# First layer of a linear-attention, two-layer expert kernel: tiles of 384 tokens, rows as output, the first expert begun with slots known a tile early

## The edit

The first layer goes through six tiles of 384 tokens, which no longer coincide with batches; the attention of batches 1, 2 and 3 lies in tiles 0, 2 and 3. `output` swaps its operands, so that rows come out. The logits are 24 products with sums on VectorE for a tile, over rows of the tile before. The gate is one Sigmoid on ScalarE instead of Exp there and two steps on VectorE. The first expert's slots are read after the routing of the first five tiles, inside the last tile, where its weights are also loaded and split and its rows gathered; the last tile is routed while that expert runs. Should the last tile bring it new tokens within its capacity, the list names it once more. The last chunk of an expert's result (64 slots) takes 16 instead of 24 products.

The core of the diff, of 1,845 lines (shapes and sites, the gate on ScalarE, the logits on VectorE, then `output` and the order of the work on TensorE):

```diff
-    HALF = S // 2
+    T = 3 * P
+    TILES = N // T
...
+        ATTENDED = {0: 1, 2: 2, 3: 3}
+            for at_, kinds_ in enumerate((("pre",), ("A",), ("B",), ("E", "K"), ("Q",), ("C",), ("D0",), ("D1",))):
+                place_ = 8 * p_ + at_
+                ATTENTION.setdefault((place_ // 3, place_ % 3), []).extend((kind_, p_) for kind_ in kinds_)
+        FIRST_GATHER = (8, 0)
+        FIRST_SPLITS = {(4, 2): ("w1", 0), (5, 2): ("w2", 0), (6, 2): ("w1", 1), (7, 2): ("w2", 1),
+                        (8, 2): ("w1", 2), (9, 2): ("w2", 2), (10, 2): ("w1", 3), (11, 2): ("w2", 3)}
...
 -                    act.activation(act_buf[:, f % 2, :], gate_ps[:, 0:HALF], ACT.Exp, scale=-1.0).then_inc(gate_exped, 1)
+                    act.activation(h_act[:, s, :], gate_ps[:, 0:T], ACT.Sigmoid).then_inc(gate_opened, 1)
...
 +                dve.scalar_tensor_tensor(out=product_buf[:, x % 2, :], in0=row_buf[:, g, :], scalar=1.0, in1=wr_all[:, :, e], op0=ALU.mult,
+                                         op1=ALU.mult, accum_out=logit[:, g, e:e + 1]).then_inc(logit_set, 1)
...
 -                    pe.matmul(ps, wo_hi[:, f, cols], h_hi[:, s, :], start=f == 0, stop=False)
-                    pe.matmul(ps, wo_hi[:, f, cols], h_lo[:, s, :], start=False, stop=False)
-                    pe.matmul(ps, wo_lo[:, f, cols], h_hi[:, s, :], start=False, stop=f == FC - 1).then_inc(out_summed, 1)
+                    pe.matmul(ps, h_hi[:, s, tokens], wo_hi[:, f, :], start=f == 0, stop=False)
+                    pe.matmul(ps, h_hi[:, s, tokens], wo_lo[:, f, :], start=False, stop=False)
+                    pe.matmul(ps, h_lo[:, s, tokens], wo_hi[:, f, :], start=False, stop=f == FC - 1).then_inc(out_summed, 1)
...
 +            for u in range(TILES):
+                tile(u)
+                for c in range(KC):
+                    if u < LAST:
+                        x_of(u + 1, c)
+                    else:
+                        turn_rows(0, 2 * c), turn_rows(0, 2 * c + 1)
+                    if c % 2:
+                        output(u, FC - LAG + c // 2)
+            hidden(0, True)
+            result(0, 0, lambda f: rank_sums(LAST) if f == 4 else None)
+            result(0, 1, lambda f: counts() if f == 2 else None)
+            result(0, 2)
+            result(0, 3)
             pe.wait_ge(list_ready, 2)
```

More of the change, by code:

```diff
@@ new lines, in linear_attention_moe_moe @@
+        MAIN = SLOTS - REST
+        hid_hi, hid_lo_rest, hid_lo = hid[:, :, 0:SLOTS], hid[:, :, SLOTS:SLOTS + REST], hid[:, :, SLOTS + REST:2 * SLOTS]
+        hid_both_rest = hid[:, :, MAIN:SLOTS + REST]
+        with ExitStack() as tiles_x:
+            x_hi = sb("x_hi", [P, KC, T], F32R, tiles_x)
+            x_lo = sb("x_lo", [P, KC, T], F32R, tiles_x)
+        xd_lo = sb("xd_lo", [P, KC, SLOTS], F32R)
+        pad = sb("pad_x", [P, 2 * KC * T - KC * SLOTS])
+        with ExitStack() as turned:
+            q_T = sb("q_T", [P, KC, 2 * T], F32, turned)
@@ new lines, in linear_attention_moe_moe @@
+        xr_buf = sb("xr_buf", [G, GB, D])
+        with ExitStack() as kqv:
+            k_buf = sb("k_buf", [G, 2, J, DH], F32, kqv)
+            q_buf = sb("q_buf", [G, 2, J, 2, DH], F32, kqv)
+            v_buf = sb("v_buf", [G, 2, J, DH + 1], F32, kqv)
+        xd_hi = sb("xd_hi", [P, KC, SLOTS], F32R)
+        pad = sb("pad_kqv", [P, 3 * 2 * J * DH + 2 * J * (DH + 1) - KC * SLOTS])
+        with ExitStack() as first_v:
+            v1_buf = sb("v1_buf", [G, 2, J, DH + 1], F32, first_v)
+            v2_buf = sb("v2_buf", [G, 2, J, DH + 1], F32, first_v)
@@ L77, in linear_attention_moe_moe @@
+        wr_all = sb("wr_all", [P, D, E])
+        with ExitStack() as first_k:
+            k1_buf = sb("k1_buf", [G, 2, J, DH], F32, first_k)
+        row_buf = sb("row_buf", [P, TC, D])
+        kv_bd = sb("kv_bd", [P, 2, PAIRS, P])
         ident = sb("ident", [P, P])
-        wr_sb = sb("wr_sb", [P, KC, E])
-        before = sb("before", [G, G], BF16)
-        ones = sb("ones", [G, G], BF16)
+        before = sb("before", [P, P], BF16)
+        ones = sb("ones", [P, P], BF16)
         zeros = sb("zeros", [G, P])
@@ L168, in linear_attention_moe_moe @@
         q_loaded = [sem(f"q_loaded{i}") for i in range(PAIRS)]
-        v_loaded = [sem(f"v_loaded{i}") for i in range(2)]
+        v_loaded = [sem(f"v_loaded{i}") for i in range(PAIRS)]
         k_parted, k_max_turned, k_maxed, k_max_spread = (sem(x) for x in ("k_parted", "k_max_turned", "k_maxed", "k_max_spread"))
@@ L174, in linear_attention_moe_moe @@
         q_normed, q_turned, qT_ready = sem("q_normed"), sem("q_turned"), sem("qT_ready")
[L175 removed]
+        raw_loaded = [sem(f"raw_loaded{i}") for i in range(3 * WP)]
         piece_hi, wg_lo_set, wv_lo_set, wo_lo_set = sem("piece_hi"), sem("wg_lo_set"), sem("wv_lo_set"), sem("wo_lo_set")
@@ L379, in _, with load_ahead @@
+            def load_ahead(b):
+                load_q(b, 0), load_k(b, 0), load_v(b, 0), load_q(b, 1)
+            load_rest(1)
+            load_ahead(2)
+            store_rows(0)
+            store_rows(1)
+            load_rest(2)
+            load_ahead(3)
+            store_rows(2)
+            load_rest(3)
+            store_rows(3)
+            store_rows(4)
             w1_src = w1.rearrange("e (c p) n -> e p c n", p=P)
@@ L407, in _ @@
-            sp.wait_ge(list_ready, 2)
-            n = sp.value_load(n_more[0:1, 0:1], min_val=1, max_val=E - 1)
+                load_piece2(e0, "w2", j)
+                if j == 2:
+                    fetch_first(e0)
+            sp.wait_ge(filled, 64)
+            for s in range(2):
+                sp.wait_ge(gathered[s], 16 * GH)
+            store_rows(LAST)
+            sp.wait_ge(list_ready, 2)
+            n = sp.value_load(n_more[0:1, 0:1], min_val=1, max_val=E)
+            e1 = sp.value_load(expert_list[0:1, 1:2], min_val=0, max_val=E - 1)
@@ L417, in _ @@
                     load_piece2(e, "w2", j)
+                e = sp.value_load(expert_list[0:1, bass.ds(i + 2, 1)], min_val=0, max_val=E - 1)
+                sp.wait_ge(h1_summed, UNITS * i + 2 * UNITS)
+                for j in range(PIECES2):
+                    load_piece2(e, "w1", j)
         @block.gpsimd
@@ new lines, in gather, with site @@
+            def gather():
+                for g in range(GB):
+                    pool.indirect_dma_start(xr_buf[:, g, :], None, rows_dram[:, :],
+                                            bass.IndirectOffsetOnAxis(ap=in_slots[:, g, 0:1], axis=0)
+                                            ).then_inc(gathered[g // GH], 16)
+            def site(u, f, m):
+                if u in ATTENDED:
+                    for kind, p in ATTENTION.get((f, m), []):
+                        attend(ATTENDED[u], kind, p)
+                if u:
+                    for kind, g in ROUTING.get((f, m), []):
+                        if kind == "W":
+                            scatter_slots(u - 1, g)
+                if u == LAST and (f, m) == FIRST_GATHER:
+                    for g in range(TC):
+                        pool.wait_ge(row_stored[g], 16 * LAST)
+                    pool.wait_ge(x_summed, KC * TILES)
+                    pool.wait_ge(first_fetched, 32)
+                    gather()
@@ L462, in split_piece @@
+                    site(u, f, 2)
+                    if u == 0:
+                        for n in pieces_at(f):
+                            split_piece(n)
             def split_piece(n):
@@ new lines, in attend @@
+                    ps = bank_of(kind, b, p)[:, 0:js * G].rearrange("d (j g) -> d j g", j=js)
+                    for lo, hi, at, u in runs(b):
+                        if u >= 2:
+                            act.wait_ge(x_summed, KC * (u - 2) + p + 1)
+                        dst = q_T[:, p, at:at + J * (hi - lo)].rearrange("d (g j) -> d j g", j=J)
+                        copy = act.activation(dst[:, js * m:js * (m + 1), :], ps[:, :, lo:hi], ACT.Copy)
+                    copy.then_inc(qT_ready, 1)
@@ L573, in split_piece, with rows_out @@
                 act.activation(hi, raw, ACT.Copy).then_inc(piece_hi, 1)
-            def x2_copy(u, c):
-                act.wait_ge(out_summed, KC * (FC * u + FC - 1) + c + 1)
-                act.activation(x2_T[:, c, :], acc_ps[c][:, 0:HALF], ACT.Copy).then_inc(x2_set, 1)
-            def tile(u, site, before=True):
+            def rows_out(u):
+                for g in range(TC):
+                    act.wait_ge(out_summed, TC * (FC * u + FC - 1) + g + 1)
+                    if u:
+                        act.wait_ge(row_stored[g], 16 * u)
+                        act.wait_ge(logit_set, E * (TC * (u - 1) + g + 1))
+                    act.activation(row_buf[:, g, :], acc_ps[g][:, :], ACT.Copy).then_inc(row_copied, 1)
@@ new lines, in site @@
+            def site(u, f, m):
+                if u in ATTENDED:
+                    for kind, p in ATTENTION.get((f, m), []):
+                        attend(ATTENDED[u], kind, p)
+                if u:
```

(305 more changed lines are left out.)

798 lines of the change are left out of this document (329 added, 469 removed), and 8 rows, old and new, of the table ATTENTION.

## The program it belongs to

```python
q_s = softmax(q, axis=-1); k_s = softmax(k, axis=2)     # each sum + 1e-9
x = (q_s @ (k_s^T @ v))                                 # heads side by side: (2304, 512)
x = (sigmoid(x @ w_gate) * (x @ w_val)) @ w_out         # first layer, every token
logits = x @ w_route
e = argmax(logits, axis=1); gate_w = softmax(logits)[e]
# every expert takes its first `capacity` tokens in order of the tokens
out[i] = gate_w[i] * (relu(x[i] @ w1[e]) @ w2[e])       # 0 for a token over capacity
```

## Baseline

| what | value |
|---|---|
| median of 3 runs (lowest, highest) | 829.55 us (829.54, 830.61) |
| profiled execution: time, span | 831.7 us, 830.1 us |
| busy share PE, DVE, ACT, POOL | 94%, 58%, 32%, 28% |
| chain that ended last, by engine | PE 87%, DVE 5%, issue 4%, DMA 2% |
| reciprocal of the sigmoid, L764, DVE | x96, 187.4 us busy, 1953 ns each |
| records of an expert's second step, L1149 | x160, 40 for one expert |
| bytes written to HBM | 14.21 MB; 2304 rows of 2 KB are 4.72 MB |

### One profiled run, no edit

One profiled execution on the slowest core, in us unless ns is written; L12 is line 12 of the kernel. 1 busy time (PEld: TensorE's weight loads), 2 busy tenths in 40 slices (PEclk: granted clock), 3 DMA queues, 4 the chain that ended last, 5 costly groups with the idle time before them and its releaser, 6 DMA issues.

```text
span 830.1 us, 15481 instructions
## 1 busy us (share of the span) xinstructions
PE 776.9 (94%) x5697; PEld 736.8 (89%) x5697; DVE 484.4 (58%) x811; ACT 261.6 (32%) x519; POOL 236.5 (28%) x243
## 2 busy tenths in 40 slices
PE   2999999999999999999999999997099999999997
PEld 1889999999999999999999999996098798898985
DVE  7788688666577965659776655555432352243320
ACT  2753243322133323214333212123232343234320
POOL 4666343121322412223222131112330141141101
PEclk9999999999999999999999999998599999999999
DMA  9898512102104000300400000006423234342301
GB/s 203 286 326 44 72 44 59 30 2 61 40 4 100 7 26 10 91 3 3 100 21 11 21 10 2 1 15 192 113 58 114 74 112 145 133 119 77 120 13 44
DMA packets 84844, 60.30 MB, mean 73 GB/s; under 512 B 47908, under 2 KB 74536, under 8 KB 84776
## 3 DMA queue, kind: packets, MB, share of 16 engines
q1 hardware_dynamic: 80328, 49.88, 24.2%
q0 software_dynamic: 4448, 9.49, 3.8%
HBM read 45.14 MB, written 14.21 MB: 72 GB/s over the span
## 4 chain that ended last, share of the span: by engine, by line
PE 87%; DVE 5%; issue 4%; DMA 2%; POOL 1%; ACT 0%; SPq 0%; DVEq 0%; POOLq 0%; ACTq 0%
PE val_ps L940 8%; PE gate_ps L940 8%; PE gate_ps L942 8%; PE val_ps L942 8%; PE gate_ps L941 8%; PE val_ps L941 8%; PE acc_ps L1012 6%; PE acc_ps L1014 6%; PE acc_ps L1013 6%; PE acc_ps L1151 4%; PE acc_ps L1150 4%; PE acc_ps L1149 4%; PE attn_ps L972 2%; PE misc_ps L1045 2%; DVE k_part L717 1%
## 5 line engine op out<-in xcount | busy, mean ns | idle before, releaser
L764 DVE RECIPROCAL act_buf<-act_buf 128x288 f32<-128x288 f32 x96 | 187.4, 1953 | 3.3
L450 POOL TENSOR_TENSOR h_lo<-act_buf,h_hi 128x288 fp32r<-128x288 f32 x96 | 77.5, 808 | 354.1 <-ACT h_hi L596 354.1
L596 ACT ACTIVATE h_hi<-act_buf 128x288 fp32r<-128x288 f32 x96 | 42.7, 445 | 276.7 <-DVE act_buf L768 276.7
L940 PE MATMUL gate_ps<-x_hi,wg_hi 128*128 128x288 f32 x384 | 120.5, 314 | 3.3 <-issue 3.3
L940 PE MATMUL val_ps<-x_hi,wv_hi 128*128 128x288 f32 x384 | 117.5, 306 | 1.6 <-DVE act_buf L768 1.6
L1012 PE MATMUL acc_ps<-h_hi,wo_hi 128*128 128x288 f32 x384 | 117.0, 305 | 0.7 <-POOL h_lo L450 0.7
L942 PE MATMUL gate_ps<-x_hi,wg_lo 128*128 128x288 f32 x384 | 113.9, 297 | 0.0
L942 PE MATMUL val_ps<-x_hi,wv_lo 128*128 128x288 f32 x384 | 113.5, 296 | 0.0
L1014 PE MATMUL acc_ps<-h_hi,wo_lo 128*128 128x288 f32 x384 | 113.3, 295 | 0.0
L1013 PE MATMUL acc_ps<-h_lo,wo_hi 128*128 128x288 f32 x384 | 113.2, 295 | 0.0
L941 PE MATMUL gate_ps<-x_lo,wg_hi 128*128 128x288 f32 x384 | 112.8, 294 | 0.0
(11 more groups left out here) (190 smaller groups left out, 1543.9 us busy)
## 6 DMA issues: line engine op xcount, KB each, us to landing
w_raw<-in_moe_w SPq DMA_DIRECT2D x32, 512.0 KB, 6.2
v_buf<-in_v SPq DMA_DIRECT2D x32, 144.0 KB, 4.0
out_rows<-zeros SPq DMA_DIRECT2D x1, 4608.0 KB
moe_rows<-shared SPq DMA_DIRECT2D x24, 192.0 KB, 2.1
k_buf<-in_k SPq DMA_DIRECT2D x14, 288.0 KB, 4.2
q_buf<-in_q SPq DMA_DIRECT2D x28, 144.0 KB, 3.3
wg_raw<-in_moe_w_gate SPq DMA_DIRECT2D x6, 512.0 KB, 8.5
wv_raw<-in_moe_w_val SPq DMA_DIRECT2D x6, 512.0 KB, 9.3
```

What stands on the lines that cost most here:

```text
L450: pool.tensor_tensor(h_lo[:, f % H_SLOTS, :], act_buf[:, f % 2, :], h_hi[:, f % H_SLOTS, :].bitcast(F32), ALU.subtract).then_inc(h_lo_set, 1)
L596: act.activation(h_hi[:, f % H_SLOTS, :], act_buf[:, f % 2, :], ACT.Copy).then_inc(h_hi_set, 1)
L764: dve.reciprocal(buf, buf).then_inc(gate_step, 1)
L940: pe.matmul(ps, whi, xhi, start=n == 0, stop=False)
```

## Expected

The prediction took TensorE, busy 94% of the span, to bound the kernel. Its terms summed as 829.5 - 11 - 23 - 30 - 7 + 9 = 767 us, range 753 to 784.

## Measured

Slower: a run takes 8.6% more time than it did.

| what | before | after |
|---|---|---|
| median (lowest, highest) | 830.08 us (829.54, 833.27), same session | 902.28 us (900.78, 904.18) |
| ratio after/before, 95% interval | | 1.0862 (1.0826 to 1.0899) |
| span of the profiled execution | 830.1 us | 902.5 us |
| PE busy; idle (span less busy) | 776.9; 53 us | 759.2; 143 us |
| granted TensorE clock, mean | 0.98 | 0.935 |

The account below looks back on a forecast made before the run.

Parts of the forecast that it names:

- TensorE bounds the kernel: Whole kernel: TensorE is busy 94% of the span, and first-layer products follow one another without a gap.
- the logits and the turning: First layer: TensorE loses logits, 2.0 us per tile, and output-row turning, 0.4 us per group; 23 us less over seven tiles.
- "Some 9 us" of new waits: Attention chains packed into fewer places, x turned over at tile ends, second expert's weights behind the list: some 9 us added.
- Fewer, wider products, 11 us less: First layer: same columns in fewer products, 173 ns for 384 columns and 228 for 512; 447 us instead of 458.
- The handover, 30 us back: Between first layer and first expert: with weights and slots ready one tile early, about 30 of 35 us come back.
- The experts' shorter last chunk: Experts' last chunk loses 8 of 24 products, 1.8 us in each of four passes: 7 us less.
- The second pass of the first expert: Last tile brings the first expert a token: it reruns, 54 us; with chain stalls near 840 us; thought unlikely.

## Afterwards

### Why the prediction was wrong

The main cause of the slowdown: the logits on VectorE stand in a lump at the start of every tile but the first, ahead of work that TensorE needs. 24 sums of 512 columns, 1.2 us each, lie in the first four of a tile's twelve steps, where VectorE runs 30 us (176.0 to 206.2 in the second tile) for what TensorE's products, at their pace, pass in about 17. TensorE waits for the gate's products and then, in order, for the token choice. With the sums spread over ten steps in four of the five tiles that have them, and the choice behind them, the kernel was 49.9 us faster (875.5 to 825.7 us, both with the first tile's loads issued early), and two tiles without attention, the second and the fifth, fell from 93.5 and 93.4 to 78.7 us. The sums were the same and VectorE was even longer busy with them (193 instead of 165 us), so it is their place that costs. With half of each sum left out the change was 67 us faster (differences between runs go by their ratios to the kernel before, run beside each).

The second cause: the first tile holds an attention batch whose second k waits in one queue behind router weights and zeros; TensorE stood 27.4 us for it. With that batch's loads issued first, the kernel was 29 us faster. The two are separate: with half sums and early loads together it took 808.5 us, 95 us less than the change, where they took 67 and 29 alone. The 767 us were not reached even so.

Point by point:

- That TensorE bounds the kernel, with products back to back: true of before, and the step that failed when it was carried over to after. The sum counted the logits and the turning as taken off TensorE (23 us gained; the turning in seven tiles, 21 groups of 0.4 us, is 8 of them and not 9) and put the logits' price on VectorE at nothing, without a reason. VectorE had the room on average, for 187 us of reciprocals went and 166 us of sums came. An average says nothing of a lump: the price was some 15 us for each of the second and fifth tiles, about 10 for each of the third and fourth (what spreading gave back), 12 for the last tile and 7 in the first expert (what half sums gave back), some 69 us in all.
- "Some 9 us" of new waits: with the lump counted here, this term was too small by over 100 us. It named the packed attention, x at tile ends and the second expert's weights, and neither the sums (some 69 us) nor the loads (29 us): that batch 1 now needs its k in the first tile was not carried through to the queue's order. A further wait of 12 us, for that batch's first k, was there as well and stayed (13.6 us) when the loads went ahead of the fills.
- Fewer, wider products, 11 us less: right in its terms. 384 columns took 174 ns and 512 took 234 ns, where 173 and 228 were reckoned, and a tile without attention and without the lump took 78.7 us, of which 74 are the forecast's products.
- The handover, 30 us back: half right. Between the last tile's value products and the first expert's hidden ones (the expert's first step) passed some 35 us before, and 8 now, not counting the layer's last output products. But those hidden products took 32.8 us instead of 25.8 with the last tile's logits on VectorE beside them (25.5 with half sums), and the stretch from their end to the second expert's hidden products 35.1 instead of 29.5, with a wait of 4.9 us for the second expert's rows. That leaves some 14 us.
- The experts' shorter last chunk: an expert's pass took 54.0 us instead of 55.3, 1.3 us each and not 1.8.
- The second pass of the first expert, named as the way to a slower kernel: it did not happen, as the trace has four passes of hidden products. The slowdown came another way.

The wider tile itself did not make the kernel slower: with early loads and spread sums the change is 0.8% faster than before. How fast it is with all sums spread and read at unit step, in one kernel, was not tried.

### What to carry to other kernels

When work moves to an engine with room, put it into the steps where the room is: set its time within each step beside the bounding engine's step, and look for what stands behind it in the same queue. When a stage is moved earlier, follow its inputs back to their place in the transfer queue; fills and constants that used to hide go behind its loads. Lay out a broadcast operand so that the engine reads neighbours, before counting what an operation costs.

### What the hardware showed

- A VectorE sum of products over 512 fp32 columns took 0.68 us (median) with neighbouring weights and 1.14 with a step of 32 bytes; bf16 at a step of 16 bytes made little difference (1.07). The Trainium skill, "Vector Engine (DVE) Microarchitecture Reference", section 5.2, says that a port streams at the full rate only over runs of two or more adjacent 4-byte words; the trace agrees. The same page's section 7 says that this kind of operation halves its throughput with two non-bf16 SBUF sources. No halving was seen here: with two fp32 sources at unit step a column took 1.3 ns (0.68 us for 512), no longer than in the gate's product (0.56 us for 384), which has one source in PSUM. One bf16 source at a step gained 0.06 us; bf16 at unit step was not run.
- In the change ten sums that met GpSimd's `h_lo` took 1.9 to 2.1 us instead of 1.1. Most `h_lo` that met sums took 1.2 to 2.4 us instead of 1.0, and three took 8.6 to 9.6 us, with a row of sums beside them. The Trainium skill, "GPSIMD Engine Reference", section 1, lists the SBUF interfaces as shared with VectorE, with contention when a VectorE instruction has two SBUF inputs; the trace agrees.
- A wait of 7.7 us cost more than itself: for 5 us behind it the granted clock was 0.50, and TensorE's products came 320 ns apart instead of 174.
